# Order of the ninth key tile's small transposes within a double slot of an attention and MLP kernel

**Profiler page.** One profiled execution on the slowest core, in us unless ns is written; L12 is line 12 of the kernel. 1 busy time (PEld: TensorE's weight loads), 2 busy tenths in 40 slices (PEclk: granted clock), 3 DMA queues, 4 the chain that ended last, 5 costly groups with the idle time before them and its releaser, 6 DMA issues.

```text
span 1254.9 us, 26974 instructions
## 1 busy us (share of the span) xinstructions
PE 1240.3 (99%) x10356; PEld 1111.4 (89%) x10356; DVE 821.3 (65%) x1649; ACT 640.1 (51%) x1197; POOL 515.2 (41%) x584
## 2 busy tenths in 40 slices
PE   8999999999999999999999999999999999999998
PEld 8787777877778789999999999999889999999997
DVE  5888888888888788767676767774343434343433
ACT  4777777777777656434343434445432323232322
POOL 4777887777777657211111111127711111111110
PEclk9999999999999999999999999999999999999999
DMA  5232233422231023000000000013300000000000
GB/s 129 64 108 61 59 76 78 111 58 59 66 88 50 26 70 106 20 1 0 0 0 0 0 0 1 1 28 116 101 27 1 25 0 25 0 25 0 11 15 26
DMA packets 85633, 51.16 MB, mean 41 GB/s; under 512 B 40224, under 2 KB 75040, under 8 KB 85536
## 3 DMA queue, kind: packets, MB, share of 16 engines
q1 hardware_dynamic: 85536, 49.82, 14.5%
HBM read 45.09 MB, written 4.72 MB: 40 GB/s over the span
## 4 chain that ended last, share of the span: by engine, by line
PE 86%; DVE 5%; POOL 3%; DMA 2%; issue 2%; ACT 2%; SPq 0%; ACTq 0%; POOLq 0%; DVEq 0%
PE h_ps L660 27%; PE y_ps L690 26%; PE ring_ps L820 12%; PE score_ps L711 12%; PE ring_ps L729 9%; DMA stage<-in_moe_w_in_dram 2%; DVE act_out L1184 1%; DVE act_out L1191 1%; POOL arg L630 1%; DVE act_out L1177 1%; POOL w_in_late_lo L615 1%; DVE arg L1166 1%; POOL w_out_late_lo L615 1%; DVE act_out L1199 0%; DMA k_raw<-in_k_dram 0%
## 5 line engine op out<-in xcount | busy, mean ns | idle before, releaser
L1100 ACT ACTIVATE g_hi<-act_out 128x384 fp32r<-128x384 f32 x192 | 100.6, 524 | 248.6 <-DVE act_out L1199 212.0
L551 POOL TENSOR_SCALAR probs<-probs,exp_inv 128x1152 f32<-128x1152 f32 x144 | 175.6, 1231 | 93.9 <-DVE exp_inv L1265 93.9
L1044 ACT ACTIVATE probs<-probs,neg_max 128x1152 f32<-128x1152 f32 x144 | 180.7, 1258 | 27.6 <-DVE probs L1275 26.9
L660 PE MATMUL h_ps<-x_hi,w_in_late_lo 128*128 128x384 f32 x576 | 193.2, 335 | 0.0
L660 PE MATMUL h_ps<-x_hi,w_in_late_hi 128*128 128x384 f32 x576 | 193.0, 335 | 0.0
L660 PE MATMUL h_ps<-x_lo,w_in_late_hi 128*128 128x384 f32 x576 | 192.8, 335 | 0.0
L630 POOL TENSOR_SCALAR arg<-arg 128x384 f32<-128x384 f32 x96 | 62.1, 647 | 304.7 <-DVE arg L1166 304.7
L1171 DVE TENSOR_SCALAR arg<-h_ps 128x384 f32<-128x384 f32 x96 | 53.4, 557 | 202.1 <-PE h_ps L660 202.1
L1275 DVE TENSOR_SCALAR_CACHE_REDUCE probs<-score_ps 128x1152 f32<-128x1152 f32 x128 | 168.7, 1355 | 16.0 <-PE ring_ps L729 14.1
L630 POOL TENSOR_SCALAR act_out<-act_out 128x384 f32<-128x384 f32 x96 | 51.6, 537 | 309.0 <-ACT act_out L1092 309.0
L820 PE MATMUL ring_ps<-probs_t,v_raw 128*64 128x288 f32 x1152 | 153.6, 411 | 2.3 <-DVE k_full L1302 0.5
(11 more groups left out here) (105 smaller groups left out, 2914.3 us busy)
## 6 DMA issues: line engine op xcount, KB each, us to landing
k_raw<-in_k_dram SPq DMA_DIRECT2D x32, 288.0 KB, 4.3
v_raw<-in_v_dram SPq DMA_DIRECT2D x32, 288.0 KB, 3.1
q_raw<-in_q_dram SPq DMA_DIRECT2D x32, 256.0 KB, 3.9
stage<-in_moe_w_in_dram SPq DMA_DIRECT2D x32, 256.0 KB, 3.1
stage<-in_moe_w_out_dram SPq DMA_DIRECT2D x32, 256.0 KB, 2.7
out_dram<-stage SPq DMA_DIRECT2D x18, 256.0 KB, 2.0
q_raw<-in_q_dram SPq DMA_DIRECT2D x32, 32.0 KB, 3.7
```

The costliest lines, as they stand in the source:

```text
L551: nc.gpsimd.tensor_scalar(probs[:, r, hd, :], probs[:, r, hd, :], exp_inv[:, r, hd:hd + 1], 1.0, ALU.mult, ALU.mult).then_inc(probs_made, 1)
L660: last = nc.tensor.matmul(h_ps[:, j % HR, 0:TB], w_in(w, j)[:, c, :], x_split[x][:, c, :], start=(c == 0 and i == 0), stop=(c == DC - 1 an ...
L1044: nc.scalar.activation(probs[:, r, hd, :], probs[:, r, hd, :], ACT.Exp, bias=neg_max[:, r, hd:hd + 1], scale=-1.0, accum_out=exp_sum[:, r, ...
L1100: nc.scalar.activation(g_hi[:, j % HR, :], act_out[:, j % HR, :], ACT.Copy)\
```

**Timings so far.**

- time, median of three runs: 1256.98 us (1256.38 to 1258.28)
- time of the profiled execution: 1256.68 us
- its span: 1254.9 us
- TensorE matmul busy (PE): 1240.3 us, 99%
- VectorE busy (DVE): 821.3 us, 65%
- ScalarE busy (ACT): 640.1 us, 51%
- GpSimd busy (POOL): 515.2 us, 41%
- granted TensorE clock: 1.00

**Reference program.**

```python
q_pool = q.reshape(B, H, S // 2, 2, D).mean(axis=3)          # 4, 8, 576, 64
scores = (1 / sqrt(D)) * q_pool @ k.transpose(0, 1, 3, 2)    # 576 x 1152 a head
scores = scores - max(scores, axis=-1)
attn = exp(scores)
attn = attn / (sum(attn, axis=-1) + 1e-9)
x = (attn @ v)                                               # then to 2304 x 512
h = x @ w_in;   x = (h * cos(h)) @ w_out
h = x @ w_in2;  out = where(h > 0, h, exp(min(h, 0)) - 1) @ w_out2
```

**Change tried.** The order of TensorE's instructions in the double slots is rewritten. The lower row half's small transposes of the ninth key tile, rest(0), stand directly behind turn_big, ahead of the wait in scores_begin and of all scores. The upper half's, rest(1), stand behind the first five (slots 1 to 3) or six (slot 0) score matmuls. Within the scores, which row half goes first is swapped in several places, and inputs(0) is in fewer parts. No instruction is added or left out; the mix slot is as it was.

```diff
--- before.py
+++ after.py
@@ -856,52 +856,52 @@
                             inputs(1)
                         elif i == 0:
 
+                            rest(0)
                             scores_begin(p, i)
-                            for w in range(3):
-                                score(p, i, 0, 0, w)
-                                score(p, i, 1, 2, w)
-                            rest(0)
+                            score(p, i, 1, 2, 0)
+                            score(p, i, 0, 0, 0)
+                            score(p, i, 1, 2, 1)
+                            score(p, i, 0, 0, 1)
+                            score(p, i, 1, 2, 2)
+                            score(p, i, 0, 0, 2)
+                            rest(1)
                             if p:
                                 pe.wait_ge(scores_drained, PASSED[p * SLOTS - 1])
+                            score(p, i, 0, 2, 0)
                             score(p, i, 1, 1, 0)
-                            score(p, i, 0, 2, 0)
-                            score(p, i, 1, 1, 1)
                             score(p, i, 0, 2, 1)
                             score(p, i, 0, 2, 2).then_inc(shared_bank_left, 1)
+                            score(p, i, 1, 1, 1)
+                            score(p, i, 0, 1, 0)
                             score(p, i, 1, 1, 2)
-                            score(p, i, 0, 1, 0)
-                            rest(1, range(0, 1))
-                            inputs(0, range(0, 1))
-                            rest(1, range(1, 2))
-                            inputs(0, range(1, 2))
+                            inputs(0)
                             pe.wait_ge(shared_bank_left, p * FULL + 1)
                             score(p, i, 1, 0, 0)
-                            inputs(0, range(2, 3))
                             score(p, i, 0, 1, 1)
                             score(p, i, 1, 0, 1)
                             score(p, i, 1, 0, 2).then_inc(scores_made[1], 1)
                             score(p, i, 0, 1, 2).then_inc(scores_made[0], 1)
                             inputs(1)
                         else:
+                            rest(0)
                             scores_begin(p, i)
+                            score(p, i, 1, 1, 0)
                             score(p, i, 0, 2, 0)
-                            score(p, i, 1, 1, 0)
+                            score(p, i, 1, 1, 1)
                             score(p, i, 0, 2, 1)
-                            score(p, i, 1, 1, 1)
                             score(p, i, 0, 2, 2).then_inc(shared_bank_left, 1)
+                            rest(1)
                             score(p, i, 0, 1, 0)
                             score(p, i, 1, 1, 2)
-                            rest(0)
+                            score(p, i, 0, 1, 1)
                             score(p, i, 1, 2, 0)
-                            score(p, i, 0, 1, 1)
+                            score(p, i, 0, 1, 2)
                             score(p, i, 1, 2, 1)
-                            score(p, i, 0, 1, 2)
+                            inputs(0, range(0, 2))
                             score(p, i, 1, 2, 2)
-                            inputs(0, range(0, 1))
+                            inputs(0, range(2, 3))
                             pe.wait_ge(shared_bank_left, p * FULL + i + 1)
                             score(p, i, 1, 0, 0)
-                            inputs(0, range(1, 3))
-                            rest(1)
                             score(p, i, 0, 0, 0)
                             score(p, i, 1, 0, 1)
                             score(p, i, 0, 0, 1)
```

**Outcome.** The kernel now needs 1.2% more time.

The kernel after takes 1271.45 us (median of four runs, 1270.84 to 1272.64) against 1256.68 us of the kernel before on the same chip. The ratio is 1.0118, 95% interval [1.0106, 1.013]: 14.8 us slower. The granted TensorE clock is 1.00 in both traces.

What follows compares the result with a forecast made beforehand. TensorE, never long idle in the attention stage, was taken as in step with VectorE's drains, GpSimd's probabilities and three PSUM banks. +0.15, +0.25 and 0 gave +0.4 us a pair, about 6 us over 15 pairs on 1256.98: 1263 us, range 1254.5 to 1271.

Steps and rivals of the forecast that it cites:

- First double slot: Small transposes in front wait for GpSimd's second normalisation, holding scores back 0.2 to 0.5 us; net +0.15 us a pair.
- Second double slot: Small transposes in front wait for VectorE's x_t copy; scores begin 0.35 us later, 0.1 us returns: +0.25 us a pair.
- Third and fourth: Double slots three and four: bank freed earlier, -0.15 us, against a held start and less even tail, +0.15; taken as 0.
- early bank: Third and fourth double slots: the bank of the second head's big transposes, filled earlier, is free earlier, about -0.15 us.
- late start: Third and fourth double slots: start held to VectorE's x_t copy, together with a less evenly pairing tail, +0.15 us.
- The feared gain: Double slots: drain mostly absorbs front waits, earlier bank saves 0.2 us in three slots a pair; 1251 us, faster chance 0.14.
- less even pairing: Tail of third and fourth double slots: opposite row halves pair less evenly, sharing the +0.15 us with the held start.

**Why the forecast had the right side and too small a size.**

A pair of heads is worked on in a mix slot and four double slots, 0 to 3. In each double slot TensorE first makes sixteen big transposes, then scores, then (not in slot 1) the second head's big transposes; a weighted sum ends it. Transposes and weighted sums share a ring of three PSUM banks, and a bank is filled anew only when VectorE or ScalarE has copied it out.

**The cause of the 14.8 us.** The lower half's small transposes of the ninth key tile were moved ahead of all scores. There TensorE waits for what other engines finish later, and the scores stand behind the wait. Moving only these transposes to the front of the kernel before made it 19.0 us slower (1275.4 against 1256.4 us). Taking them from the front again, with the new score order and a still early upper half, gave 1256.57 us against 1256.59 us. The new order of the scores by itself gave 1256.5 us. By the waits of the kernel after, the transposes stand 6.9 us for GpSimd's normalised probabilities (nearly all in slot 0, 0.47 us a time) and 6.1 us for the bank that VectorE's x_t copy frees (slot 1). Before, the small transposes came behind a round of scores: 0.05 us after GpSimd's end in slot 0 (302.60 to 302.65) and 0.38 us after the copy's end in slot 1 (335.12 to 335.50), so neither wait showed.

In the trace after, ready scores do not pass a waiting transpose: in slot 0 the drain that they need ends at 339.14, the transpose waits until 339.55, and the scores start at 339.66. The Trainium skill, "TensorE: Matmul & The Clock Gate", Part 2, says that only weight loads are pulled ahead and that matmuls stay in program order; this case agrees.

**First double slot: direction right, size half.** The forecast took +0.15 us a pair and measured was +0.31. It read a pair in which VectorE's drain of the mix slot came late anyway: scores started at 328.72, 0.93 us behind the big transposes that began at 327.79. In the usual pair they start 0.57 us behind (301.49 to 302.06), and GpSimd ends at 300.16 + 2.44 = 302.60, so most of the front wait is not hidden. That odd pair's stretch from weighted sum to weighted sum is 10.08 us where nearly all others have 9.76. After, the scores start 1.28 us behind the big transposes, 0.71 later, where a delay of 0.2 to 0.5 us had been taken; 0.38 us comes back in the rest of the slot.

**Second double slot: mechanism right, size +0.25 against +0.39.** The wait for the x_t copy was foreseen. The scores start 1.15 us behind the big transposes instead of 0.69 (307.51 to 308.20), so 0.46 us is lost where 0.35 was taken, and 0.08 us comes back where 0.1 was. The forecast let the transpose start 0.03 us after the copy's end, and measured are 0.15 us (345.74 to 345.89). With the new order in this slot alone the kernel took 1262.8 us, 6.4 us more.

**Third and fourth: the step that failed most.** The forecast took 0, an early bank of 0.15 us against a late start of 0.15; no row stood behind either size. Measured were +0.15 and +0.24 us (0.21 in most pairs), and 1261.3 us with these two slots changed alone, 4.7 us more. The early bank did its part, the second head's big transposes starting 0.28 us sooner after the scores in slot 3. But the weighted sum behind them needs a bank that the inputs' transposes leave, and its copy moved little: it starts 0.29 us behind those big transposes instead of 0.10. So about 0.08 us is won, against 0.32 us of later start.

That later start is the same kind of front wait. In slot 3 the x_t copy cannot begin before the weighted sum ends (329.01), and ends at 329.47. The last two big transposes start at 329.39, and the first small one only at 329.61, 0.22 us later, where the big ones follow each other, two and two, every 0.06 us. In slot 2 VectorE's read of the weighted sum's bank ends at 351.10, and the first small transpose starts at 351.24, 0.23 us after the last big one. That this read sets the start in slots 2 and 3 is taken from the timeline; no run took it away. Nor did a run move the inputs' transposes, so what the early bank would give with an earlier copy stays open.

The Trainium skill, "Perfetto Trace Analysis", Optimization Strategy, says that the same gap repeating on the engine that should be saturated can mean too few buffers. The trace agrees so far as the wait for x_t comes 14 times, 0.43 or 0.44 us each, and each time for a bank of the ring of three; no run here had more banks.

**The sum.** 0.4 us a pair was forecast and 1.09 us measured (stretches of 26.29 and 27.38 us); of the 0.69 us missed, 0.16 are slot 0, 0.14 slot 1 and 0.39 slots 2 and 3. The time forecast was 1263 us, and its range ended at 1271.0, just under the 1271.45 us measured. The feared gain, in which the drain absorbs the front waits and the early bank saves 0.2 us in three slots, did not come. Without the front waits the early bank saved nothing; behind them the rest of the change gave back about 4 us (19.0 against 14.8 us).

**What to carry to other kernels.**

In a queue that runs in order, place an instruction by when its last input is ready in the usual round, not by when it would be useful: what stands behind it waits too. To see how much slack it has, read the ends of its producers in several rounds, since one round can be the odd one. Freeing a buffer earlier pays only up to the next buffer that is freed late; before counting such a gain, find the wait that comes behind it.

**What the runs showed that was not expected.**

- Swapping which row half's score comes first, and how the inputs' transposes are split, made no difference (ratio 1.0002 [0.9992, 1.0011]), though the forecast had feared a less even pairing.
- A slot's cost is separate: the new order in slot 0, slot 1, and slots 2 and 3, each alone, cost 5.1, 6.4 and 4.7 us, with the other slots' stretches in nearly every pair within 0.1 us of before.
- Booked waits are not the loss. With the small transposes back behind the first scores, TensorE is booked 9.7 us of waits at the weighted sums that the kernel before has not, and takes the same time (1256.57 against 1256.59 us). In slots 2 and 3 of the kernel after it is the other way round: the scores start 0.2 to 0.3 us later and no wait is booked there.
- PE's busy time fell from 1240.3 to 1235.4 us while the kernel got 14.8 us slower. The Trainium skill, "Perfetto Trace Analysis", Identifying the Most-Contended Engine, warns that the matmul busy share is no good measure of how near TensorE is to its peak. These traces agree in so far as the same 10356 matmuls have 4.9 us less busy time in the slower kernel; how near the peak either is, no run here shows.
